# Second MoE of a fused attention and MoE kernel: the leaky function's two sides on ScalarE, their join on VectorE, and another order of both engines' work

**Trace summary.** How to read it: one execution, slowest core, us unless ns; L and a number is a source line. 1 busy time by engine, 2 the same in 40 slices (tenths; PEclk the granted TensorE clock), 3 DMA queues, 4 the chain that set the end, 5 groups by cost and what they waited for, 6 DMA issues and landing times.

```text
span 808.2 us, 12660 instructions
## 1 busy us (share of the span) xinstructions
PE 785.2 (97%) x4460; PEld 733.2 (91%) x4460; DVE 632.1 (78%) x1066; ACT 454.6 (56%) x888; POOL 380.9 (47%) x330
## 2 busy tenths in 40 slices
PE   6999999999998999999999999999999999999998
PEld 6899999999977999999988888899999999888886
DVE  5999999999998788831399888659786028998884
ACT  3788888888887567652353342246676225522331
POOL 3342352352317866763544443186785545434320
PEclk9999999999999999999999999999999999999999
DMA  7955655654501021321313113031212222131102
GB/s 168 215 121 116 141 114 115 141 115 93 122 5 53 1 79 57 94 60 59 113 38 104 53 53 105 27 131 52 79 53 70 74 92 79 53 100 57 53 27 78
DMA packets 98750, 67.87 MB, mean 84 GB/s; under 512 B 31640, under 2 KB 86936, under 8 KB 98688
## 3 DMA queue, kind: packets, MB, share of 16 engines
q1 hardware_dynamic: 97056, 66.67, 31.4%
q10 hardware_dynamic: 1568, 0.39, 0.2%
q0 software_dynamic: 64, 0.00, 0.0%
HBM read 45.10 MB, written 3.15 MB: 60 GB/s over the span
## 4 chain that ended last, share of the span: by engine, by line
PE 73%; DVE 14%; ACT 7%; issue 2%; POOL 2%; DMA 1%; DVEq 0%; POOLq 0%; ACTq 0%
PE psum L1854 17%; PE psum L1856 16%; PE psum L1855 16%; PE psum L1750 9%; PE psum L1832 6%; ACT prob L944 3%; PE psum L1811 3%; PE psum L1808 3%; ACT pt_hi L918 2%; DVE g_lo L1627 1%; DVE expg L1579 1%; DVE sf L1617 1%; DVE in_lo L1570 1%; DVE t_lo L1520 1%; DVE in_lo L1562 1%
## 5 line engine op out<-in xcount | busy, mean ns | idle before, releaser
L1279 DVE TENSOR_TENSOR pt_lo<-psum,pt_hi 128x384 fp32r<-128x384 f32 x192 | 97.2, 546 | 10.8 <-ACT pt_hi L918 9.6
L918 ACT ACTIVATE pt_hi<-psum 128x384 fp32r<-128x384 f32 x192 | 83.8, 489 | 33.6 <-PE psum L1750 30.8
L944 ACT ACTIVATE prob<-psum,rbias 128x768 f32<-128x768 f32 x96 | 95.9, 999 | 6.6 <-DVE rbias L1294 6.6
L1750 PE MATMUL psum<-ident,prob 128*128 128x128 f32 x576 | 82.8, 280 | 8.4 <-ACT prob L944 8.2
L1286 DVE TENSOR_REDUCE negmax<-psum 128x1 f32<-128x768 f32 x96 | 90.7, 945 | 0.2 <-PE psum L1811 0.2
L1750 PEld LDWEIGHTS psum<-ident,prob 128*128 128x128 f32 x576 | 64.1, 141 | 22.7 <-ACT prob L944 18.4
L848 POOL TENSOR_TENSOR w_lo<-w_out_raw,w_hi 128x512 fp32r<-128x512 f32 x32 | 46.7, 1483 | 66.2 <-ACT w_hi L1152 66.2
L1855 PE MATMUL psum<-w_lo,g_hi 128*128 128x512 f32 x192 | 76.0, 396 | 0.0
L1856 PE MATMUL psum<-w_hi,g_lo 128*128 128x512 f32 x192 | 75.7, 394 | 0.0
L1854 PE MATMUL psum<-w_hi,g_hi 128*128 128x512 f32 x192 | 75.5, 393 | 0.0
L837 POOL TENSOR_TENSOR w_lo<-w_raw,w_hi 128x1024 fp32r<-128x1024 f32 x18 | 43.5, 2419 | 61.8 <-ACT w_hi L969 61.8
(11 more groups left out here) (217 smaller groups left out, 2361.2 us busy)
## 6 DMA issues: line engine op xcount, KB each, us to landing
w_out_raw<-moe_w_out SPq DMA_DIRECT2D x32, 256.0 KB, 2.9
w_raw<-moe_w_in SPq DMA_DIRECT2D x32, 256.0 KB, 3.8
w_raw<-moe_w_gate SPq DMA_DIRECT2D x24, 256.0 KB, 3.2
w_raw<-moe_w_val SPq DMA_DIRECT2D x24, 256.0 KB, 3.3
w_raw<-moe_w_out SPq DMA_DIRECT2D x32, 192.0 KB, 2.7
ka<-tk_hi SPq DMA_DIRECT2D x30, 192.0 KB
raw_k<-k SPq DMA_DIRECT2D x16, 192.0 KB, 3.2
raw_v<-v SPq DMA_DIRECT2D x8, 384.0 KB, 3.4
```

What stands on the lines that cost most here:

```text
L918: nc.scalar.activation(pt_hi[:, at // GROUP % 2, 3 * hf:3 * hf + 3, t_cols(t)], u.rearrange("p (k n) -> p k n", k=3), ACT.Copy).then_inc(h ...
L944: nc.scalar.activation(prob[:, g % 2, :].rearrange("p (h n) -> p h n", h=2), psum[:, s0:s0 + 2, 0:HALF], ACT.Exp, bias=rbias[:, u, 0:1], s ...
L1279: nc.vector.tensor_tensor(pt_lo[part], u.rearrange("p (k n) -> p k n", k=3), pt_hi[part].bitcast(fp32), ALU.subtract).then_inc(lo_ok, 1)
L1750: ins = nc.tensor.transpose(u[:, n * P:n * P + P], tile, ident[:, :])
```

**Timings so far.**

| what | value |
|---|---|
| median of 3 runs (lowest, highest) | 808.98 us (807.67, 811.75) |
| the profiled execution's own time, and its span | 810.02 us, 808.2 us |
| PE busy, share of the span | 785.2 us, 97% |
| DVE busy | 632.1 us, 78% |
| ACT busy | 454.6 us, 56% |
| POOL busy | 380.9 us, 47% |
| PE in the chain that ended last | 73% (DVE 14%, ACT 7%) |
| granted TensorE clock, 680 to 760 us | 1.00 |

**Reference program.**

```python
def reference(...):
    attn_out = _attn_ref(q, k, v, proj)           # 2 x 8 heads, 768 tokens, masked by hash buckets
    x = attn_out.transpose(0, 2, 1, 3).reshape(1536, 512)
    x = _moe_ref(x, w_gate, w_val, w_out)         # 512 -> 1536 -> 512, silu
    return _moe2_ref(x, w_in, w_out, alpha)

def _moe2_ref(x, w_in, w_out, alpha):             # x 1536 x 512, w_in 512 x 2048, w_out 2048 x 512
    h = x @ w_in
    g = np.maximum(h, 0.0) + alpha * np.minimum(h, 0.0)
    return (g @ w_out).astype(np.float32)
```

**Modification.** In the kernel before, VectorE computes the leaky function of a tile in two instructions: alpha times the minimum with zero into `neg`, and then the maximum with zero plus `neg`. In the changed kernel, ScalarE writes both sides (`sides`): the Relu of the negated tile into `neg`, and the Relu of the tile in place (for c11 from PSUM into g11). VectorE joins them in one instruction with a negated alpha, which ScalarE computes once ahead of the first MoE. The tiles are now made in one order (c11, c12, c22, c21 of each block) where before c11 of block 1 came ahead of c22 and c21 of block 0. TensorE's waits for the reading of c11's bank are on `side_ok` in place of `gf_ok`. The two engines' orders of work around it change, as the diff shows.

```diff
 G_ORDER = [(j, name) for j in range(BLOCKS) for name in ("c11", "c12", "c22", "c21")]
-G_MADE = G_ORDER[0:2] + [G_ORDER[4]] + G_ORDER[2:4] + G_ORDER[5:]
...
+            act.wait_ge(alpha_in, 16)
+            nc.scalar.activation(minus_alpha[:, :], alpha_c[:, :], ACT.Copy, scale=-1.0).then_inc(alpha_ok, 1)
...
+            def sides(b, j, name):
+
+
+                n = g_count(b, j, name)
+                if name == "c11":
+
+                    act.wait_ge(prod_ok, prod_count(b, j, "p2"))
+                    if n > 4:
+
+                        act.wait_ge(glo_ok, n - 4)
+                    h, dst = psum[:, block_bank(j, "p2"), 0:HALF], g11
+                else:
+
+                    act.wait_ge(comb_ok, comb_count(b, j, name))
+                    h = dst = {"c12": c12, "c21": c21, "c22": c22}[name]
+                if n > 2:
+
+                    act.wait_ge(gf_ok, n - 2)
+                nc.scalar.activation(neg[:, n % 2, :], h, ACT.Relu, scale=-1.0)
+                nc.scalar.activation(dst, h, ACT.Relu).then_inc(side_ok, 1)
+
             def round_g(b, j, name):
 
-                act.wait_ge(gf_ok, g_made(b, j, name))
...
                 keep(b, 0, "p5")
                 x2_sum(b, 1, "t3")
                 x2_sum(b, 1, "t4")
+                sides(b, 0, "c11")
                 round_quarters(b, 1)
                 round_sums(b, 1)
                 round_g(b, 0, "c11")
+                sides(b, 0, "c12")
+                round_g(b, 0, "c12")
                 for j in range(1, BLOCKS):
+                    if j > 1:
+                        sides(b, j - 1, "c22")
                     keep(b, j, "p1")
                     keep(b, j, "p5")
                     if j == 1:
-                        round_g(b, 0, "c12")
-                    else:
-                        round_w2_out(b, j)
+                        sides(b, j - 1, "c22")
+                    sides(b, j - 1, "c21")
                     round_g(b, j - 1, "c22")
                     round_g(b, j - 1, "c21")
-                    if j == 1:
-                        round_w2_out(b, j)
+                    sides(b, j, "c11")
+                    round_w2_out(b, j)
+                    round_g(b, j, "c11")
                     if j + 1 < BLOCKS:
                         round_quarters(b, j + 1)
                         round_sums(b, j + 1)
-                    round_g(b, j, "c11")
+                    sides(b, j, "c12")
                     round_g(b, j, "c12")
+                sides(b, BLOCKS - 1, "c22")
+                sides(b, BLOCKS - 1, "c21")
                 round_g(b, BLOCKS - 1, "c22")
                 round_g(b, BLOCKS - 1, "c21")
...
             def leaky(b, j, name):
-                n = g_made(b, j, name)
-                if name == "c11":
-                    h, dst = product(b, j, "p2"), g11
-                else:
-                    h = dst = {"c12": c12, "c22": c22, "c21": c21}[name]
-
-                    dve.wait_ge(comb_ok, comb_count(b, j, name))
+
+                n = g_count(b, j, name)
+                dve.wait_ge(side_ok, n)
+                tile = {"c11": g11, "c12": c12, "c21": c21, "c22": c22}[name]
                 f = 2 * j + int(name[1]) - 1
-                nc.vector.tensor_scalar(neg[:, n % 2, :], h, 0.0, alpha_c[:, f:f + 1], ALU.min,
-                                        ALU.mult).then_inc(neg_ok, 1)
-
-                dve.wait_ge(neg_ok, n)
-                nc.vector.scalar_tensor_tensor(dst, h, 0.0, neg[:, n % 2, :], ALU.max, ALU.add).then_inc(gf_ok, 1)
+                nc.vector.scalar_tensor_tensor(tile, neg[:, n % 2, :], minus_alpha[:, f:f + 1], tile, ALU.mult,
+                                               ALU.add).then_inc(gf_ok, 1)
...
                 sums_low(b, 0)
                 x2_lower(b, 1)
 
+                quarters_low(b, 1)
+                upper_sum(b, 0)
+                sums_low(b, 1)
                 leaky(b, 0, "c11")
-                upper_sum(b, 0)
-                quarters_low(b, 1)
                 result_12(b, 0)
-                sums_low(b, 1)
+                g_low(b, 0, "c11")
                 lower_sum(b, 0)
-                g_low(b, 0, "c11")
+                leaky(b, 0, "c12")
                 result_21(b, 0)
                 result_22(b, 0)
-                leaky(b, 0, "c12")
-                leaky(b, 1, "c11")
                 g_low(b, 0, "c12")
-                leaky(b, 0, "c22")
-                leaky(b, 0, "c21")
-                g_low(b, 0, "c22")
-                g_low(b, 0, "c21")
                 for j in range(1, BLOCKS):
-                    if j > 1:
-                        leaky(b, j, "c11")
-                        g_low(b, j - 1, "c22")
-                        g_low(b, j - 1, "c21")
-                        if j + 1 < BLOCKS:
-                            quarters_low(b, j + 1)
-                            sums_low(b, j + 1)
-                        g_low(b, j, "c11")
+                    leaky(b, j - 1, "c22")
+                    leaky(b, j - 1, "c21")
+                    g_low(b, j - 1, "c22")
+                    g_low(b, j - 1, "c21")
+                    leaky(b, j, "c11")
+                    g_low(b, j, "c11")
                     upper_sum(b, j)
                     result_12(b, j)
-                    if j == 1:
+                    if j + 1 < BLOCKS:
                         quarters_low(b, j + 1)
                         sums_low(b, j + 1)
-                        lower_sum(b, j)
-                        g_low(b, j, "c11")
-                        leaky(b, j, "c12")
+                    leaky(b, j, "c12")
+                    lower_sum(b, j)
+                    if j == 1:
                         result_21(b, j)
+                        result_22(b, j)
+                        g_low(b, j, "c12")
                     else:
-                        leaky(b, j, "c12")
-                        lower_sum(b, j)
-                    result_22(b, j)
-                    leaky(b, j, "c22")
-                    g_low(b, j, "c12")
-                    if j > 1:
+                        result_22(b, j)
+                        g_low(b, j, "c12")
                         result_21(b, j)
-                    leaky(b, j, "c21")
+                leaky(b, BLOCKS - 1, "c22")
+                leaky(b, BLOCKS - 1, "c21")
                 g_low(b, BLOCKS - 1, "c22")
                 g_low(b, BLOCKS - 1, "c21")
...
                 if name == "p1" and j > 0:
 
                     if j == 1:
-                        pe.wait_ge(gf_ok, g_made(b, 0, "c11"))
+                        pe.wait_ge(side_ok, g_count(b, 0, "c11"))
                     else:
                         pe.wait_ge(comb_ok, comb_count(b, j - 1, "u3"))
                 elif name == "p5" and j > 0:
                     pe.wait_ge(keep_ok, n + 2)
                 elif name == "p6" and j > 0:
 
-                    pe.wait_ge(gf_ok, g_made(b, j, "c11"))
+                    pe.wait_ge(side_ok, g_count(b, j, "c11"))
                 elif name == "p7":
 
                     pe.wait_ge(comb_ok, comb_count(b, j, "u2"))
```

More of the change, by code:

```diff
@@ L170, in moe_attention_kernel @@
         alpha_c = sb("alpha_c", [P, F2])
+        minus_alpha = sb("minus_alpha", [P, F2])
         psum = ctx.enter_context(nc.psum_tensor("psum", [P, 8, 512], fp32))
@@ L342, in moe_attention_kernel @@
         out_ok = sem("out_ok")
-        neg_ok = sem("neg_ok")
+        alpha_ok = sem("alpha_ok")
+        side_ok = sem("side_ok")
         gf_ok = sem("gf_ok")
@@ L387, in g_count @@
             return 4 * BLOCKS * b + G_ORDER.index((j, name)) + 1
-        def g_made(b, j, name):
-            return 4 * BLOCKS * b + G_MADE.index((j, name)) + 1
         def x2_count(b, part, k):
@@ L1162, in keep @@
                                      ACT.Copy).then_inc(keep_ok, 1)
+            def sides(b, j, name):
[12 more added lines that the diff above has]
+                nc.scalar.activation(dst, h, ACT.Relu).then_inc(side_ok, 1)
             def round_g(b, j, name):
-                act.wait_ge(gf_ok, g_made(b, j, name))
+                act.wait_ge(gf_ok, g_count(b, j, name))
                 if j > 1 and name == "c11":
@@ L1434, in _ @@
             dve.wait_ge(xlo_ok, X_DONE)
-            dve.wait_ge(alpha_in, 16)
+            dve.wait_ge(alpha_ok, 1)
             def first_gate(b, f):
```

**Effect.** The kernel needs nearly the same time, 0.48% more.

| | median | lowest to highest | ratio to before, 95% interval |
|---|---|---|---|
| before (12 runs) | 809.25 us | 807.52 to 811.75 | |
| changed kernel (12 runs) | 813.16 us | 812.04 to 816.12 | 1.0048 (1.0036 to 1.0059) |

The change costs 3.9 us, 0.48%. The profiled execution of the changed kernel took 812.9 us, with a span of 810.5 us (810.02 and 808.2 us before).

What follows compares the result with a forecast made beforehand. The prediction took TensorE to set the pace in the second MoE; passage delays of 1.1 us in two batches (2.2 us), with stretched VectorE instructions +2.6 us, gave 811.6 us, range 807.8 to 816.5 us.

Steps and rivals of the forecast that it cites:

- p1's copy is late, and the delay stays: Passage from block 0 to 1: copy ends about 686.65, not 684.67; p3 starts 1.1 us later, and the delay stays.
- 1.1 us for each batch: Passage from block 0 to 1: p3's delay; 2.2 us over two batches, +2.6 us with stretched VectorE instructions.
- no gain and no loss in the steady blocks: Second MoE's steady blocks: the moved work lies off TensorE's path and ScalarE has room, so no change.
- at most some 3.5 us can be won: Second MoE: TensorE's waits from 675 us to the end sum to 1.8 us, capping two batches' gain.
- a stall of 0.3 us in each steady block: 14 steady blocks: tiles' longer way between engines adds 4.2 us, giving 815.8 us; slower by over 0.5% had chance 0.27.

Runs made afterwards that it cites:

- alpha in place: Changed kernel with alpha negated in place, so no tile is added; 811.68 us, ratio 1.0022 to before.
- both edits: Changed kernel with block 1's copies ahead of the sides of c12, and alpha negated in place; 807.26 us, ratio 0.9972 to before.
- the order alone: Changed kernel's order on both engines, but VectorE's two leaky instructions as before, no sides on ScalarE, no added tile; 809.75 us, ratio 1.0007 to before.
- the split in the old order: Kernel before in its own order, with ScalarE's sides and VectorE's join, alpha in place; 828.14 us, ratio 1.0228 to before.
- the copies first: Changed kernel with u3, c21, c22 and the copies of p1 and p5 of block 1 moved ahead; 809.77 us, ratio 1.0001 to before.

**Why the prediction was right in its direction, and where its sum was off.**

The forecast was 811.6 us, 2.6 us more than before and most likely within 0.5%; 813.16 us was measured, 3.9 us or 0.48% more, inside the range given.

**The main cause is the passage from block 0 to block 1.** The change puts u3, the sum that frees p1's place, behind the join and g_low of c11 on VectorE, and the copy of p1 of block 1 behind the sides, the join and the rounding of c12 on ScalarE. TensorE waits 1.9 us for that copy in each batch, where it had waited 0.6 us for ScalarE ahead of the next product. With only the copies and u3, c21, c22 moved ahead again, the changed kernel took 809.77 us, a ratio of 1.0001 to before in place of 1.0048.

- **The step "p1's copy is late, and the delay stays"** was right. Counted from block 0's first product, the copy was expected to end at 11.8 us (686.65 less 674.86) and p2 started 12.2 us after it (688.53 less 676.30). With the new order and no split at all, the stretch from block 0's first product to the first output tile was still 14.77 and 14.72 us long against 12.96 and 12.94, so the order makes the stall and not ScalarE's extra instructions.
- **The term "1.1 us for each batch", or 1.3 with the allowance for stretched VectorE instructions, was too small.** It was 1.46 us in batch 0, since g_low of c11 took 1.12 us and not some 0.55, and 3.01 us in batch 1. Half of the latter is the clock, which the sum put at nothing: behind the wait TensorE was granted 1.2 GHz for some 3.4 us, and matmuls of 384 columns started every 0.32 us in place of every 0.17. In the twelve runs of the changed kernel, the four with a mean granted clock of 0.992 to 0.994 took 814.2 to 816.1 us and the eight with 0.996 or 0.998 took 812.0 to 813.7 us. The two versions with the copies moved ahead, whose longest wait in the second MoE is 0.9 us, had no run under 0.995. The mean clock alone does not decide, though: the kernel before had runs at 0.993 and 0.994 that took 809.9 and 809.0 us, within the spread of its other runs.
- **The step "no gain and no loss in the steady blocks" failed.** They gained 1.40 and 1.32 us. In the kernel before, TensorE waited 0.8 us ahead of p7 of block 2 for u2, which stood behind the weights' pieces and sums on VectorE, and for shorter times in blocks 4 and 6. The new order alone, with VectorE as loaded as before, takes them to 104.92 us from 106.89, so it is the order that gives this, and not the relief of VectorE.
- **The step "at most some 3.5 us can be won" was too low.** It was the sum of TensorE's waits. In the later blocks of the kernel before these waits are 1.0 and 1.2 us, but the new order alone shortened the same blocks by 1.97 and 2.23 us, counted from starts of matmuls.
- **A term was missing: where the tiles lie.** The change adds a tile of 64 bytes in each partition ahead of most others. The kernel before with just such an unused tile took 0.19% more (ratio 1.0019, 1.0009 to 1.0029), and the changed kernel without it 0.26% less. In the down products of the first MoE, which no line of the change touches, the same matmuls took 50.6 to 50.8 us with the tile and 50.0 us without, in each of eight traces.
- **The rival, a stall of 0.3 us in each steady block,** did not come: the changed kernel shows no wait of TensorE over 0.3 us behind the passage.

So the sum is: passage +3.8 us (0.47%, clock included, and net of the 0.9 us wait in each batch that its repair uncovers) and the tile's place +2.1 us, which make 5.9 us; 3.9 us was measured, and the 2.0 us between them is what the later blocks give back. With the copies and sums ahead and alpha negated in place, so that no tile is added, the kernel took 807.26 us, a ratio of 0.9972 (0.9962 to 0.9982). The forecast came close partly because a missed loss and a missed gain, about 2 us each, cancelled.

**What to carry to other kernels.**

Where one engine sets the pace and is fed by queues of fixed order, ask of each edit what now stands ahead of the instruction that the pacing engine waits for next; moving work between two idle-enough engines was worth next to nothing here (with the tiles in their old place, the passage and the later blocks of batch 0 took 119.40 us with the split and 119.69 us without it in the same order), and two copies and three sums moved ahead were worth 0.5%. Look for passages, where a pipeline starts and has nothing to hide behind, apart from steady blocks. Count what a wait costs from starts of matmuls and from the granted clock, not from the view of waits alone; and when a small edit adds a tile, time that tile alone, as it can be as large as the effect under study.

**What the runs showed of the hardware that was not expected.**

- **Where tiles lie changes the pace of matmuls.** With later tiles 64 bytes higher in each partition, 288 matmuls of 384 columns took 50.63 to 50.77 us (176 ns each), and 49.99 to 50.01 us (174 ns each) where they lay before. Five traces without the added 64 bytes (before, alpha in place, both edits, the order alone, the split in the old order) have the short time, and three with them (the changed kernel, the copies first, the unused tile) the long one, with no wait and the clock at 1.00. Not every stage reacts in the same way: with the unused tile alone, the later blocks of the second MoE took 0.34 and 0.27 us less than before, and the whole kernel changes by 1.4 to 2.5 us in the three pairs. Which of the shifted tiles matters, and why, was not tried.
- **The lower clock came behind a wait of about 2 us, but not each time.** A wait of 1.9 us in work that is otherwise dense was followed by some 3.4 us at 1.2 GHz in batch 1 and not in batch 0 of the same execution, in both traces with that wait. Two waits of 0.9 and 1.5 us with two products between them were not followed by it. What decides between the two batches stays open.
- **g_low on VectorE takes between 0.54 and 1.67 us** for the same 128x384 subtraction of SBUF tiles. The one of 1.12 us in the passage falls together with GpSimd's sums of weight pieces (684.35 to 688.0 us in the changed kernel). Of the 64 in the second MoE of the changed kernel, the 17 that took 1.10 us or more ran beside GpSimd's work for 0.68 us or more, and the 47 others, of 0.54 to 0.56 us, for at most 0.21 us. That the two engines hold each other up was not isolated.
